# Attention's scores and value products as plain fp32 products on block-diagonal operands in a fused attention and mixture-of-experts kernel

### Which function is being tuned?

```python
def _attn_ref(q, k, v):                       # 8 x 8 heads x 576 x 64
    scores = scale * np.matmul(q_c, k_c.transpose(0, 1, 2, 4, 3))   # chunks of 64 rows
    scores = scores - np.max(scores, axis=-1, keepdims=True)
    attn = np.exp(scores)
    attn = attn / (np.sum(attn, axis=-1, keepdims=True) + 1e-09)
    out = np.matmul(attn, v_c)
...
def _moe_ref(x, w_in, w_out, s, b):           # x 4608 x 512, w_in 512 x 2048
    h = x @ w_in
    r = np.maximum(h, 0.0)
    g = s * (r * r) + b
    return (g @ w_out).astype(np.float32)
...
def _moe2_ref(x, w_skip, w_gate, w1, w2):     # 8 experts, 512 x 1024 and 1024 x 512
    do_compute = x @ w_skip > 0
    ...
    e_idx = np.argmax(logits, axis=1)
    ...
        h = np.maximum(xc[mask] @ w1[e], 0.0)
        y[mask] = gate_w[mask, None] * (h @ w2[e])
```

### What does the change do?

All chunks' scores and value products are now plain fp32, on block-diagonal q and v that are laid out beforehand: four products of 64 columns each for the scores and four for the values, in place of four and six split products of 256. What splits q, k, v and the turned probabilities, and what adds the parts of the scores, is gone from ScalarE, VectorE and GpSimd. For a chunk, the load of q and k is 384 KB instead of 512, that of v 256 KB instead of 128, into two buffers instead of one. The value products of chunks 0 to 3 move from step 2c + 4 to step 2c + 5, where they stand ahead of the next chunk's turn and the scores of the one after.

```diff
             found = []
             for c in range(CPT):
-                for name, at in (("D", 2 * c + 4), ("C", 2 * c + 3), ("B", 2 * c + 1), ("A", max(2 * c - 1, 0))):
+                for name, at in (("D", 2 * c + (5 if c < CPT - 2 else 4)), ("C", 2 * c + 3), ("B", 2 * c + 1), ("A", max(2 * c - 1, 0))):
                     if at == f:
                         found.append((name, c))
...
-            def lo_of_qk(n, c):
-
-                pool.wait_ge(qk_hi, 2 * (n - 2 * CPT) + 1)
-                pool.tensor_tensor(q_stack, qk_raw[:, c % SLOTS, 0:4 * P], q_stack.bitcast(F32),
-                                   ALU.subtract).then_inc(qk_split, 1)
-                pool.wait_ge(qk_hi, 2 * (n - 2 * CPT) + 2)
-                pool.tensor_tensor(k_rest, qk_raw[:, c % SLOTS, 4 * P:8 * P], k_hi.bitcast(F32),
-                                   ALU.subtract).then_inc(qk_split, 1)
-
-            def lo_of_v(n):
-
-                pool.wait_ge(v_hi_done, n - CPT + 1)
-                pool.tensor_tensor(v_lo[:, :], v_raw[:, :], v_hi[:, :].bitcast(F32), ALU.subtract).then_inc(v_split, 1)
...
             def attention(stage, n, c):
-                if stage == "B" and n < 2 * CPT:
-                    pe.wait_ge(qk_in[c % SLOTS], 16 * (c // SLOTS + 1))
+                z = c % SLOTS
+                loads = CPT // SLOTS * (n // CPT - 1) + c // SLOTS + 1
+                if stage == "B":
+                    pe.wait_ge(qk_in[z], 16 * loads)
                     pe.wait_ge(exp_done, n)
                     for j in range(4):
-                        mm = pe.matmul(s_ps[:, j * CHUNK:(j + 1) * CHUNK], qk_raw[:, c % SLOTS, j * P:(j + 1) * P],
-                                       qk_raw[:, c % SLOTS, 4 * P + j * CHUNK:4 * P + (j + 1) * CHUNK], start=True, stop=True)
-                    mm.then_inc(scores_done, 1)
-                elif stage == "B":
-                    pe.wait_ge(qk_split, 2 * (n - 2 * CPT + 1))
-                    pe.wait_ge(x_ready, n if c == 0 else n - 1)
-                    if n == 2 * CPT:
-                        pe.wait_ge(exp_done, n)
-                    else:
-                        pe.wait_ge(scores_summed, n - 2 * CPT)
-                    for j in range(4):
-                        js = slice(j * P, (j + 1) * P)
-                        mm = pe.matmul(pair_ps[:, j * 256:(j + 1) * 256], q_stack[:, js], k_both[:, :, js],
-                                       start=True, stop=True)
+                        mm = pe.matmul(s_ps[:, j * CHUNK:(j + 1) * CHUNK], qk_raw[:, z, j * P:(j + 1) * P],
+                                       qk_raw[:, z, 4 * P + j * CHUNK:4 * P + (j + 1) * CHUNK], start=True, stop=True)
                     mm.then_inc(scores_done, 1)
                 if stage == "C":
                     pe.wait_ge(probs_done, n + 1)
                     pe.wait_ge(probs_kept, n)
                     for J in range(2):
-                        mm = pe.transpose(turned_probs[:, J, :],
+                        mm = pe.transpose(turned_probs[:, J * P:(J + 1) * P],
                                           probs[:, c % 2, 2 * J:2 * J + 2, :].rearrange("p a n -> p (a n)"), ident[:, :])
                     mm.then_inc(probs_turned, 1)
                 if stage == "D":
-                    pe.wait_ge(v_split, n - CPT + 1)
+                    pe.wait_ge(v_in[z], 16 * loads)
                     pe.wait_ge(probs_kept, n + 1)
                     pe.wait_ge(x_ready, n)
-                    if n >= 2 * CPT:
-                        pe.wait_ge(scores_summed, n - 2 * CPT + (1 if c == CPT - 1 else 2))
-                    for x in range(2):
-                        for m, (vt, pt) in enumerate(((v_lo, p_hi), (v_hi, p_lo), (v_hi, p_hi))):
-                            mm = pe.matmul(av_ps[:, x * 256:(x + 1) * 256], vt[:, x * P:(x + 1) * P],
-                                           pt[:, :, :, x * CHUNK:(x + 1) * CHUNK], start=m == 0, stop=m == 2)
+                    for j in range(4):
+                        js = slice(j * CHUNK, (j + 1) * CHUNK)
+                        mm = pe.matmul(whole_av[:, js], v_raw[:, z, j * P:(j + 1) * P], probs_t[:, c % 2, js],
+                                       start=True, stop=True)
                     mm.then_inc(av_done, 1)
 
...
-            def attention(stage, n, c, z, j):
-                cs = slice(c * CHUNK, (c + 1) * CHUNK)
-                z2 = c % SLOTS
-                loads = CPT // SLOTS * (j - 1) + c // SLOTS + 1
-                if stage == "A" and n >= 2 * CPT:
-                    act.wait_ge(qk_in[z2], 16 * loads)
-                    act.wait_ge(scores_done, n)
-                    act.activation(q_stack, qk_raw[:, z2, 0:4 * P], ACT.Identity, scale=low_half).then_inc(qk_hi, 1)
-                    keep(k_hi, qk_raw[:, z2, 4 * P:8 * P]).then_inc(qk_hi, 1)
-                if stage == "B" and n >= 2 * CPT:
-                    act.wait_ge(scores_done, n + 1)
-                    for x in range(2):
-                        xs = slice(64 * x, 64 * x + 64)
-                        last = keep(s_rest[xs, :, :], s_blocks[xs, :, 1, x, :])
-                    last.then_inc(scores_kept, 1)
+            def attention(stage, n, c, z):
                 if stage == "B2":
                     act.wait_ge(max_done, n + 1)
                     act.activation(row_bias[:, :], row_max[:, :], ACT.Copy, scale=-SCALE).then_inc(row_bias_done, 1)
                     act.wait_ge(row_bias_done, n - CPT + 1)
-                    scores = probs[:, c % 2, :, :] if n >= 2 * CPT else whole_scores
                     for h in range(4):
-                        last = act.activation(probs[:, c % 2, h, :], scores[:, h, :], ACT.Exp,
+                        last = act.activation(probs[:, c % 2, h, :], whole_scores[:, h, :], ACT.Exp,
                                               bias=row_bias[:, h:h + 1], scale=SCALE)
                     last.then_inc(exp_done, 1)
                 if stage == "C":
                     act.wait_ge(probs_turned, n + 1)
-                    for y in range(2):
-                        ys = slice(64 * y, 64 * y + 64)
-                        last = keep(p_hi[ys, :, y, :], turned_probs[ys, :, :])
-                    last.then_inc(probs_hi, 1)
-                    act.wait_ge(v_in, 16 * (n - CPT) + 16)
-                    keep(v_hi[:, :], v_raw[:, :]).then_inc(v_hi_done, 1)
+                    keep(probs_t[:, c % 2, :], turned_probs).then_inc(probs_kept, 1)
                 if stage == "D":
                     act.wait_ge(av_done, n + 1)
-                    for J in range(2):
-                        Js = slice(64 * J, 64 * J + 64)
-                        last = keep(TH1[Js, z, :, cs].rearrange("p (x y) s -> p x y s", x=2), av_blocks[Js, :, J, :, :])
-                    last.then_inc(x_hi, 1)
+                    keep(TH1[:, z, :, c * CHUNK:(c + 1) * CHUNK],
+                         whole_av.rearrange("p (k s) -> p k s", k=KT)).then_inc(x_hi, 1)
 
...
-                    order = {1: "AgCDB", FT - 1: "DgCAB"}.get(f, "CgBAD" if route else "CDgBA")
+                    order = "gCD" if f == 1 else "DgC" if f == FT - 1 else "CgD" if route else "CDg"
...
             def attention(stage, n, c, z):
-                cs = slice(c * CHUNK, (c + 1) * CHUNK)
-                halves = [slice(64 * x, 64 * x + 64) for x in range(2)]
-                if stage == "C":
-                    dve.wait_ge(probs_hi, n - CPT + 1)
-                    for y, ys in enumerate(halves):
-                        last = dve.tensor_tensor(p_lo[ys, :, y, :], turned_probs[ys, :, :],
-                                                 p_hi[ys, :, y, :].bitcast(F32), ALU.subtract)
-                    last.then_inc(probs_kept, 1)
-                if stage == "B" and n < 2 * CPT:
+                if stage == "B":
                     dve.wait_ge(scores_done, n + 1)
                     dve.tensor_reduce(row_max[:, :], whole_scores, AX.X, ALU.max).then_inc(max_done, 1)
-                elif stage == "B":
-                    dve.wait_ge(scores_kept, n - 2 * CPT + 1)
-                    for x, xs in enumerate(halves):
-                        last = dve.tensor_tensor(probs[xs, c % 2, :, :], s_blocks[xs, :, 0, x, :], s_rest[xs, :, :], ALU.add)
-                    last.then_inc(scores_summed, 1)
-                    dve.wait_ge(scores_summed, n - 2 * CPT + 1)
-                    dve.tensor_reduce(row_max[:, :], probs[:, c % 2, :, :], AX.X, ALU.max).then_inc(max_done, 1)
                 if stage == "B2":
                     dve.wait_ge(exp_done, n + 1)
                     dve.tensor_reduce(row_sum[:, :], probs[:, c % 2, :, :], AX.X, ALU.add).then_inc(sum_done, 1)
@@ -1240,11 +1134,10 @@
                     inv = row_inv[:, :].unsqueeze(2).broadcast_to([P, 4, CHUNK])
                     dve.tensor_tensor(probs[:, c % 2, :, :], probs[:, c % 2, :, :], inv, ALU.mult).then_inc(probs_done, 1)
                 if stage == "D":
```

(121 more changed lines are left out.)

13 lines of the change are left out of this document (3 added, 10 removed).

### Where does the old version spend its time?

One profiled execution on the slowest core, in us unless ns is written; L12 is line 12 of the kernel. 1 busy time (PEld: TensorE's weight loads), 2 busy tenths in 40 slices (PEclk: granted clock), 3 DMA queues, 4 the chain that ended last, 5 costly groups with the idle time before them and its releaser, 6 DMA issues.

```text
span 1312.2 us, 20850 instructions
## 1 busy us (share of the span) xinstructions
PE 1305.5 (99%) x6950; PEld 1152.5 (88%) x6950; DVE 915.6 (70%) x2165; ACT 790.1 (60%) x1777; POOL 363.5 (28%) x330
## 2 busy tenths in 40 slices
PE   9999999999999999999999999999999999999999
PEld 8998999999998999999899999988887888888887
DVE  5767979798897979789797978867649763233232
ACT  4766858677675858677585867745448652222222
POOL 6223323232333323233342424211121111111111
DMA  7432313131131303122131313143629631111110
GB/s 286 148 130 82 113 35 111 29 121 49 53 113 37 112 27 124 45 66 100 41 109 41 109 45 100 34 144 85 245 93 331 237 123 40 48 40 40 47 40 27
DMA packets 61578, 124.66 MB, mean 95 GB/s; under 512 B 11848, under 2 KB 20296, under 8 KB 61360
## 3 DMA queue, kind: packets, MB, share of 16 engines
q1 hardware_dynamic: 44496, 88.98, 20.7%
q10 hardware_dynamic: 10880, 20.97, 4.6%
q0 software_dynamic: 6112, 13.56, 3.3%
HBM read 99.14 MB, written 27.08 MB: 96 GB/s over the span
## 4 chain that ended last, share of the span: by engine, by line
PE 98%; DVE 1%; ACT 0%; POOL 0%; issue 0%; DVEq 0%; ACTq 0%
PE h_ps L765 31%; PE y_ps L780 30%; PE h_ps L877 13%; PE y_ps L891 13%; PE pair_ps L746 4%; PE pair_ps L728 2%; PE pair_ps L885 2%; PE t_ps L735 1%; PE t_ps L863 1%; PE h_ps L681 0%; PE pair_ps L716 0%; PE pair_ps L689 0%; PE y_ps L707 0%; PE pair_ps L707 0%; PE pair_ps L946 0%
## 5 line engine op out<-in xcount | busy, mean ns | idle before, releaser
L765 PE MATMUL h_ps<-rows_t_hi,weights_lo 128*128 128x384 f32 (+1 forms) x772 | 261.1, 338 | 0.2 <-DVE rows_t_lo L1246 0.2
L765 PE MATMUL h_ps<-rows_t_hi,weights_hi 128*128 128x384 f32 (+1 forms) x772 | 260.4, 337 | 0.0
L765 PE MATMUL h_ps<-rows_t_lo,weights_hi 128*128 128x384 f32 (+1 forms) x772 | 259.1, 336 | 0.0
L1313 DVE SCALAR_TENSOR_TENSOR products<-scratch,wide 128x512 f32<-128x512 f32 x297 | 238.9, 805 | 7.4
L780 PE MATMUL y_ps<-weights_hi,g_lo 128*128 128x512 f32 x576 | 228.6, 397 | 1.2 <-DVE g_lo L1292 1.0
L780 PE MATMUL y_ps<-weights_lo,g_hi 128*128 128x512 f32 x576 | 226.6, 393 | 0.0
L1073 ACT ACTIVATE scratch<-h_ps 128x384 f32<-128x384 f32 x192 | 94.5, 492 | 218.8 <-PE h_ps L765 217.2
L780 PE MATMUL y_ps<-weights_hi,g_hi 128*128 128x512 f32 x576 | 225.7, 392 | 0.0
L1292 DVE TENSOR_TENSOR g_lo<-scratch,g_hi 128x384 fp32r<-128x384 f32 x192 | 123.8, 645 | 80.0 <-ACT g_hi L998 76.9
L998 ACT ACTIVATE rows_t_hi<-pair_ps 64x256 fp32r<-64x256 f32 (+2 forms) x195 | 86.1, 441 | 116.8 <-PE pair_ps L885 113.2
L765 PEld LDWEIGHTS h_ps<-rows_t_hi,weights_lo 128*128 128x128 f32 x772 | 145.2, 188 | 12.2 <-DVE rows_t_lo L1246 4.4
(11 more groups left out here) (189 smaller groups left out, 2497.1 us busy)
## 6 DMA issues: line engine op xcount, KB each, us to landing
qk_raw<-in_qk SPq DMA_DIRECT2D x60, 512.0 KB, 3.5
expert_raw<-in_w ACTq DMA_DIRECT2D x30, 512.0 KB, 6.3
expert_raw<-in_w SPq DMA_DIRECT2D x22, 512.0 KB, 6.1
out<-scratch SPq DMA_DIRECT2D x12, 768.0 KB, 3.7
x_rows<-scratch SPq DMA_DIRECT2D x12, 768.0 KB, 5.8
v_raw<-in_v SPq DMA_DIRECT2D x66, 128.0 KB, 2.1
scratch<-in_w ACTq DMA_DIRECT2D x10, 512.0 KB, 5.7
wide<-in_w_out SPq DMA_DIRECT2D x7, 512.0 KB, 5.9
```

The lines of the kernel that those rows point to most:

```text
L765: mm = pe.matmul(h_ps[f % 2][:, begin:end], w[:, f // PAIR, kt, fs], x[:, z, kt, begin:end], start=kt == 0 and n == 0, stop=kt == KT - 1 a ...
L1313: dve.scalar_tensor_tensor(products[:, :], x2_sb[:, t, :], 1.0, gate_w[:, e, :], ALU.mult, ALU.mult, accum_out=logits[:, t, e:e + 1]).then ...
```

### How fast was the old version?

| | before |
|---|---|
| median of three runs | 1316.68 us (1314.28 to 1318.21) |
| the profiled execution | 1314.01 us, span 1312.2 us |
| TensorE products, busy | 1305.5 us (99%) |
| TensorE weight loads, busy | 1152.5 us (88%) |
| VectorE, ScalarE, GpSimd, busy | 915.6, 790.1, 363.5 us |
| TensorE in the chain that ended last | 98% |
| TensorE, 241 to 312 us | busy 71.00 us of 71.00, granted clock 1.00 |

### Did it help?

Run time went up by 2.5%.

The changed kernel takes 1347.74 us (1347.71 to 1348.92), against 1315.48 us for the kernel before (four runs each, 1313.66 to 1318.21 for the kernel before): a ratio of 1.0246, 95% interval 1.0225 to 1.0267, or about 32 us slower. The profiled executions stand at spans of 1312.2 and 1346.0 us, 33.8 us apart.

The account below looks back on a forecast made before the run. TensorE, busy 99% of the span, was taken to bound the kernel. Scores and values added 3.64 us a tile, 36.4 us in ten, plus 1.1 in the first: 37.5 us more, 1354 us expected, between 1344 and 1364.

Parts of the forecast that it names:

- TensorE bounds the kernel: Wherever the change acts: TensorE busy 99% of the span, the last-ending chain on it for 98%, no idle time between products.
- relief of other engines is worth nothing: ScalarE, VectorE and GpSimd: work spared there, the splitting and sum of scores, is off the path and gives nothing back.
- scores cost 0.42 us more for each chunk: Turn with scores, six times a tile: plain 1.03 us plus 0.08 behind, against 0.69 split; 2.52 us a tile.
- values cost 0.16 us more beside the turn and scores and 0.24 alone: Value products: plain 0.87 us against 0.71 split; four chunks at 0.16, two at 0.24; 0.64 + 0.48 us a tile.
- the later place of four value products brings no wait: Moved value products: the first row product needing them stands a whole tile's end away, so no wait is added.
- the 0.1 us between the small records: Opening and first tile: late operands there, elsewhere the 256-column rate; 66 chunks at -0.28 us, 1298 us; chance of faster 0.03.
- The 0.43 us that this way gave to four value products: Value products if small records run at the 256-column rate: about 0.43 us for four, scores costing nothing more.
- the value term: Value products: 0.16 us more in four chunks and 0.24 in two, 0.64 + 0.48 us a tile.

### Why was the prediction right, and where its sum was off?

The kernel became 32.3 us slower, and the main cause is TensorE's weight loads. A plain fp32 product runs as two records, each with a weight load of 128 columns of its own, and 64 moved columns are too few to cover it. With four extra plain value products put into the changed kernel, 16, 32, 64 and 128 columns each cost 0.88 to 0.89 us for the four, and 256 columns 1.73 us: 0.22 us a product up to 128 columns, of which the kernel uses 64. With 96 weight columns loaded instead of 128, and still 64 moved, four such products cost 0.71 us, so the price goes with what is loaded. Four fp32r products of 64 moved columns, which have one load each, cost 0.44 us, half as much as the plain ones. The split form has one load for a product and 256 columns under it: 0.118 us each (0.71 / 6). Eight plain records for the four value products (0.81 us) replace six split ones (0.71 us), and eight replace four for the scores. Two pages of the Trainium skill bear on this. "TensorE: Matmul & The Clock Gate", section "LDWEIGHTS (loading the stationary operand)", has the load take a time that goes by its columns. By its formula that is, as an estimate, 107 ns for 128 columns and 80 ns for 96, and the traces come near: 0.89 / 8 = 0.11 us and 0.71 / 8 = 0.09 us a load. For 64 and 32 columns the formula gives 53 and 27 ns, and there they do not agree: four extra products cost 0.81 and 0.76 us, about 0.10 us a load, with an idle time in it whose cause is open. "FP8 and Floating Point Precision", section "TensorE Precision Notes", has true fp32 as four passes; the trace agrees, since with 256 columns one of the two records takes 0.216 us (1.73 / 8), which at the granted 2.4 GHz is about two times 256 columns (0.213 us).

Point by point:

- That TensorE bounds the kernel and that relief of other engines is worth nothing: right in the main. It is busy without a gap through the tiles compared, in both kernels, and with about 200 us of work gone from each of the other three the tile of 75.71 us became one of 79.08. With only the scores changed, VectorE lost 115 us and the kernel became 24.0 us slower. There are two small exceptions, and neither was in the sum. The first product of each next tile had waited for the last chunk's low part, and that wait, 0.2 us a tile, went with the value products' new form. And the second tile's first split scores had waited for GpSimd's splitting, which cost about 0.35 us once (from the first tile's sums over the rows, at 102.30 and 102.99 us, to these scores it is 9.58 us before and 9.23 after the change).
- That scores cost 0.42 us more for each chunk, 25.2 us in sixty: right in mechanism and size. With the scores alone plain the kernel took 1338.41 us against 1314.44, +24.0 us. Its tile was 78.27 us long against 75.71, 2.56 us more, and six times 0.42 is 2.52. Of the 1.2 us between the forecast and the run 0.34 is the wait ahead of the second tile's first scores, which this run is spared too; what is left is within the run's interval of 2.2 us to either side.
- That values cost 0.16 us more beside the turn and scores and 0.24 alone, 12.3 us in all: right in direction, too high. The term was taken from the opening stage, where the four products took 0.87 us; inside a tile they take 0.84 beside the turn (210.05 to 210.88) and 0.81 alone. So it is 0.13 and about 0.19 us. With the values alone plain, all standing alone, the kernel took 1325.14 us, +10.7 us: 66 times 0.19 is 12.5, less the 0.2 us a tile of the wait that went, which leaves 10.5.
- That the later place of four value products brings no wait, and saves what a plain block costs behind it: right. With them put back to the old step the changed kernel took 1349.81 us instead of 1347.74, and its tile 79.25 us instead of 79.08. The sum of the parts is 24.0 + 10.7 = 34.7 us against 35.4 measured in that place and 32.3 in the new one.
- That the 0.1 us between small records might be a matter of the opening and first tile alone, which would have made the kernel 1298 us: false. The same 0.10 us (0.81 / 8) stands in every tile, and it is the load's. The 0.43 us that this way gave to four value products has no row behind it either: four split products of 256 columns take 0.47 us (187.72 to 188.19 in the kernel before).

The sum was 37.5 us and the measured loss 32.3. The difference is the value term (9.9 us by the blocks inside a tile, eleven times 4 x 0.13 + 2 x 0.19, instead of 12.3), the wait at the tile's end that went (2 us in ten tiles), and about 0.35 us at the second tile; these are 4.8 us of the 5.2, and the rest is not traced. The step that was mis-sized is the value products' price, read from a stage with other neighbours.

The first row product (into `y_ps`) behind a plain block holds the engine for 0.32 us instead of 0.24. These 0.08 us look like the same load seen from the next product. Behind split scores the row product's weight load begins 0.11 us ahead of it (206.88, product at 206.99 in the kernel before); behind plain ones it begins 0.02 us ahead (211.90 and 211.92). The loads behind are then late by that much, once for each block. This is read from the traces and was not tried by itself.

### What carries over to other kernels?

Where TensorE is busy without gaps, count weight loads before columns: a plain fp32 product pays two loads of 128 columns, 0.22 us here, however few columns are moved up to 128, while one fp32r product moves 256 columns in 0.12 us. Splitting into high and low parts on engines that are off the path is cheaper than their busy time suggests; removing it from engines at 28 to 70% busy gave back only the waits that it ended last, here 0.2 us a tile and 0.35 us once. Measure a block to the product behind it, and not only to the next group of records: the fp32r products of 64 columns seemed to take 0.36 us for four, and the eight records behind them took 0.08 us longer for it. Take a block's price from a place with the same neighbours, since the same four products took 0.87 us in the opening, 0.84 beside a turn and 0.81 alone.

### What did the runs show of the hardware?

Four plain products with 16 and with 128 moved columns cost the same within 0.01 us (0.88 to 0.89). With 96 weight columns instead of 128 they cost 0.71 us. Eight weight loads in a row took 0.97, 0.85, 0.54 and 0.47 us for 128, 96, 64 and 32 columns. Going over to loads of 64 or 32 columns from 128 came with 0.25 us of idle time of the weight loads that the profile calls "issue", and the first product began 0.10 us late; with 96 columns neither appeared. So four products with 64 weight columns cost more in all (0.81 us) than four with 96 (0.71). An fp32r product of 64 columns with 128 weight columns took 0.11 us against 0.118 with 256.
